# 384 bytes left free behind the attention's buffers of a fused attention, gating and Fourier kernel

## The chip, the cores and the metric

The kernel runs on one core of one Trainium2 chip. The metric is the device time of one execution in microseconds (us); the time before is the median of three runs. A core has TensorE (PE in the profile; its weight loads stand in a row of their own as PEld), VectorE (DVE), ScalarE (ACT), GpSimd (POOL) and SyncE (SP), which issues most of the transfers. Its on-chip memory SBUF has 128 partitions, and a tile takes the same byte offsets in each of them. This document is about those offsets.

## The reference

Three layers follow each other, for a batch of 4 sequences of 768 tokens with 384 channels (8 heads of 48).

```python
# 1: linear attention with a decay for every channel, for each batch and head
for t in range(S):
    state = alpha[:, :, t, :, None] * state + einsum('bhd,bhe->bhde', k[:, :, t], v[:, :, t])
    y[:, :, t] = einsum('bhd,bhde->bhe', q[:, :, t], state)
# 2: spatial gating, x is y by token
h = gelu(x @ w_in)                          # 384 -> 1024
u, v = h[..., :512], h[..., 512:]
v_n = (v - mean(v)) / sqrt(var(v) + 1e-6) * g_ln
v_s = einsum('ts,bsd->btd', w_sg, v_n) + b_sg[None, :, None]
x1 = x + (u * v_s) @ w_out                  # 512 -> 384
# 3: Fourier mixing over tokens and channels, then two dense products
u = x1 + real(fft(fft(x1, axis=1), axis=2))
un = (u - mean(u)) / sqrt(var(u) + 1e-6)
out = u + relu(un @ w_ch1) @ w_ch2          # 384 -> 1536 -> 384
```

## The kernel before

**Staging.** The program has two parts. In the first one (`phase1`, up to about 370 us) each sequence passes the attention in six chunks of 128 tokens and then the gating layer; the attention of the next sequence is worked in between the steps of the gating layer of this one. In the second one (`phase2`, from about 370 us) each sequence passes the two large dense products, with the Fourier mixing of the next one in between. The order of steps on each engine is written out by hand in tables (`P1_ORDER`, `P2_AT` and others), and every engine walks through it alone, with semaphores between the engines.

**The dense products.** Nearly all of TensorE's work is in them. Each factor is kept as a high and a low part in the type `F32R`, and a product is three passes: high by high, high by low, low by high. One pass is one matmul with a weight load of 128 columns (4 bytes x 128 = 512 bytes in each partition) and a moving operand of 384 columns (1536 bytes), in the v half of the first product 512 columns (2048 bytes). The helper `product` (its matmul is L1315) issues the passes; `tile_products` (L1321, L1322, L1325) issues those of the output products and puts a semaphore wait ahead of the three matmuls of L1325. In the code's names, "stationary" is the operand that is loaded:

- v half: stationary `x`, moving `w_in`. u half: stationary `w_in`, moving `x`.
- spatial product: stationary `vn`, moving `w_sg`. Its output product: stationary `gated` (`gs`), moving `w_out`.
- hidden product of the second part (step "h"): stationary `w_c1_0`, `w_c1_1`, `w_c1_2` (three tiles of the weights of 384 -> 1536, one for each 128 of the inputs, written `w_c` in the profile), moving `ut`. Nine matmuls: three for `w_c1_0`, three for `w_c1_1`, three for `w_c1_2`.
- output product of the second part (step "o"): stationary `hidden_hi` and `hidden_lo`, moving `w_c2` (also `w_c` in the profile). Nine matmuls: six of L1321 and L1322 in turn, then three of L1325.

**The placement.** `build` gives out SBUF by a cursor. It starts at byte 16512, and `region(nbytes)` rounds each request up to 32 bytes. Behind each other lie: the tiles of queries and of the Fourier folds (`at_q`), constants and small statistics, the weights (`at_w`, then `at_sg`), the attention's buffers (`at_akq`, then `at_att`), and then `at_yn` and all that follows it: `at_x` (the tiles `x`, later `ut`), `at_vn` (`vn`, in the second part staging of weights and `w_c1_2`), `at_vg` (`v_gelu`, later `hidden_lo`), `at_ug` (`u_gelu`, later `hidden_hi`), `gated`, `gs`, `x1_half` and the last tiles.

All tiles of the dense products are cut at steps of 512 bytes, so each tile has one offset modulo 512 for all of its slices. With the sizes in `build`, the cursor stands at 33632 = 65 x 512 + 352 for `at_w`, and `w_in`, `w_out`, `w_sg`, `w_c1_0`, `w_c1_1` and `w_c2` all lie at 352 modulo 512. `at_yn` stands at 139232 = 271 x 512 + 480, and `x`, `ut`, `vn`, `gs`, `hidden_hi`, `hidden_lo` and `w_c1_2` all lie at 480. `w_c1_2` is placed in the region of `vn`, not in that of the weights:

```python
w_c1 = [place(f"w_c1_{n}", [P, 2, F2], F32R, at_w + n * 8 * F2 if n < KD - 1 else at_vn + 4 * PIECE)
        for n in range(KD)]
```

Of the kernel before, what the change touches and what calls it, by code (L numbers as in the profile page):

```python
# [23 lines left out]
P = 128  # L24
B, H, S, D = 4, 8, 768, 48
DM = H * D
# [9 lines left out]
G = H // 2  # L36
PP = 2 * D
# [144 lines left out]
def build(nc, akq, v_in, w_first, w_second, g_ln, b_sg, tab_ch, tab_seq, constants_in, rows_in, x1_dram, out):  # L182
    with ExitStack() as ctx:
# [6 lines left out]
        def region(nbytes):  # L190
            at = cursor[0]
            cursor[0] += (nbytes + 31) // 32 * 32
            return at
# [35 lines left out]
        raw_bytes = (4 * NR + 31) // 32 * 32  # L229
        at_akq = region(raw_bytes + 2 * 4 * DM)  # L230
        at_v = at_akq + raw_bytes
        at_att = region(2 * 2080 + 4 * 4 * G * P + 4 * DM + 8 * G * P + 3 * 4 * G * PP + 32)
        at_yn = region(4 * NT * DM)

        def attention_set(at_raw, at, tag):
# [1567 lines left out]
```

## Time and profile before

| | us |
|---|---|
| median of 3 runs | 709.14 |
| lowest, highest | 708.25, 710.12 |
| the profiled execution, device time | 709.82 |
| its span, first to last instruction | 708.0 |

The span is 1.8 us shorter than the device time of the same execution. The profile gives for each engine the time in which it was busy, groups of instructions with the same line and operands, the stretches of a timeline, and the chain of work that ended last. The duration of a matmul in it reaches from its start to its modelled end and overlaps with the next one; the pace of TensorE is read from the distance of two starts. The start of the weight load that belongs to the next matmul falls together with the start of a matmul, within 0.01 us.

### The profile page before, as it was taken

How to read it: one execution, taken by the hardware profiler on the slowest of the kernel's cores; microseconds unless marked ns; L12 is line 12 of the kernel's file. 1: busy time of each engine (PE TensorE's matmuls, PEld its weight loads, DVE VectorE, ACT ScalarE, POOL GpSimd, SP SyncE). 2: the span in 40 equal slices, each digit the busy share in tenths (PEclk: the TensorE clock that was granted, in tenths of full speed). 3: DMA queues.
4: the chain of work that ended last, by engine and by line, in shares of the span. 5: the costliest groups of instructions: out<-in, count | busy, mean ns of one | idle time of the engine just before them, and what ended most of it. 6: DMA issues, size and time to landing. Idle time of an engine off the chain costs nothing.

```text
span 708.0 us, 13500 instructions
## 1 busy us (share of the span) xinstructions
PE 698.4 (99%) x5572; PEld 671.9 (95%) x5572; DVE 447.0 (63%) x877; ACT 201.2 (28%) x386; POOL 80.8 (11%) x125
## 2 busy tenths in 40 slices
PE   8999999999999999999999999999999999999998
PEld 7789999899998999989989999999999999999998
DVE  7999888877888669669587735481734626331212
ACT  2565110441123311244326221242222422222111
POOL 1022000310003000150213103010300201000000
PEclk9999999999999999999999999999999999999999
DMA  9787232313322133241356221020300200000000
GB/s 271 231 207 168 62 103 73 97 51 90 97 73 63 52 90 97 63 152 45 112 154 206 77 73 41 3 72 28 112 2 34 67 0 33 0 33 1 16 19 34
DMA packets 21358, 56.69 MB, mean 80 GB/s; under 512 B 2404, under 2 KB 14824, under 8 KB 21304
## 3 DMA queue, kind: packets, MB, share of 16 engines
q1 hardware_dynamic: 18104, 44.53, 20.2%
q0 software_dynamic: 3056, 11.26, 6.1%
q8 instruction: 40, 0.66, 0.4%
q10 hardware_dynamic: 144, 0.13, 0.1%
q14 instruction: 14, 0.11, 0.0%
HBM read 46.45 MB, written 9.46 MB: 79 GB/s over the span
## 4 chain that ended last, share of the span: by engine, by line
PE 89%; DVE 7%; DMA 2%; issue 1%; POOL 0%; SPq 0%; ACT 0%; DVEq 0%
PE bank L1315 52%; PE bank L1321 9%; PE bank L1325 9%; PE bank L1322 9%; PE bank L1347 3%; PE bank L1370 2%; PE bank L1362 2%; PE bank L1628 1%; DMA decay_k_q_b<-in_akq 1%; PE bank L1355 1%; DMA u_new_early<-x_scratch,mirrored_rows 1%; PE bank L1614 1%; PE bank L1340 1%; PE bank L1492 1%; DVE rev_b L1002 1%
## 5 line engine op out<-in xcount | busy, mean ns | idle before, releaser
L1315 PE MATMUL bank<-ut_hi,w_c 128*128 128x384 f32 x576 | 164.0, 341 | 0.0
L1262 DVE SCALAR_TENSOR_TENSOR hidden_lo<-bank,hidden_hi 128x384 fp32r<-128x384 f32 x96 | 53.3, 555 | 160.0 <-ACT hidden_hi L938 159.8
L1315 PEld LDWEIGHTS bank<-ut_hi,w_c 128*128 128x128 f32 x576 | 105.7, 188 | 0.5 <-issue 0.5
L938 ACT ACTIVATE hidden_hi<-bank 128x384 fp32r<-128x384 f32 x96 | 47.1, 490 | 202.6 <-PE bank L1315 202.5
L1315 PE MATMUL bank<-ut_lo,w_c 128*128 128x384 f32 x288 | 96.9, 336 | 0.0
L1321 PE MATMUL bank<-w_c_hi,hidden_hi 128*128 128x384 f32 x258 | 87.5, 339 | 0.0
L1322 PE MATMUL bank<-w_c_lo,hidden_hi 128*128 128x384 f32 x258 | 87.4, 339 | 0.0
L1315 PE MATMUL bank<-w_sg_hi,vn_hi 128*128 128x384 f32 x192 | 66.0, 344 | 0.0
L1315 PE MATMUL bank<-w_sg_lo,vn_hi 128*128 128x384 f32 x192 | 64.9, 338 | 0.0
L1315 PE MATMUL bank<-w_sg_hi,vn_lo 128*128 128x384 f32 x192 | 64.9, 338 | 0.0
L1325 PE MATMUL bank<-w_c_hi,hidden_lo 128*128 128x384 f32 x258 | 59.2, 338 | 0.0
L1315 PEld LDWEIGHTS bank<-ut_lo,w_c 128*128 128x128 f32 x288 | 54.3, 188 | 0.0
L887 ACT CAST gated_hi<-gated 128x384 fp32r<-128x384 f32 x32 | 16.4, 513 | 112.9 <-DVE gated L1164 112.9
L1321 PEld LDWEIGHTS bank<-w_c_hi,hidden_hi 128*128 128x128 f32 x258 | 48.5, 188 | 0.0
L1322 PEld LDWEIGHTS bank<-w_c_lo,hidden_hi 128*128 128x128 f32 x258 | 48.5, 188 | 0.0
L1325 PEld LDWEIGHTS bank<-w_c_hi,hidden_lo 128*128 128x128 f32 x258 | 46.8, 188 | 0.0
L1315 PEld LDWEIGHTS bank<-w_sg_hi,vn_hi 128*128 128x128 f32 x192 | 36.1, 188 | 0.8 <-issue 0.2
L1315 PEld LDWEIGHTS bank<-w_sg_lo,vn_hi 128*128 128x128 f32 x192 | 36.1, 188 | 0.0
L1315 PEld LDWEIGHTS bank<-w_sg_hi,vn_lo 128*128 128x128 f32 x192 | 36.1, 188 | 0.0
L1315 PE MATMUL bank<-x_hi,w_in_hi 128*128 128x384 f32 x96 | 33.3, 347 | 0.4 <-ACT v_gelu L856 0.4
L1321 PE MATMUL bank<-w_out_hi,gated_hi 128*128 128x384 f32 x96 | 33.2, 346 | 0.3 <-DVE x_half L1110 0.3
L1315 PE MATMUL bank<-x_lo,w_in_hi 128*128 128x384 f32 x96 | 32.5, 338 | 0.0
(239 smaller groups left out, 1355.9 us busy)
## 6 DMA issues: line engine op xcount, KB each, us to landing
decay_k_q<-in_akq SPq DMA_DIRECT2D x19, 673.8 KB, 4.7
x_scratch<-x_half SPq DMA_DIRECT2D x8, 579.0 KB, 4.0
out_tiles<-u_kept SPq DMA_DIRECT2D x24, 192.0 KB, 2.0
values<-in_v SPq DMA_DIRECT2D x18, 192.0 KB, 4.6
x_quarters<-x_scratch SPq DMA_DIRECT2D x16, 168.9 KB, 2.9
raw_first_a<-in_w_first SPq DMA_DIRECT2D x3, 768.0 KB, 7.9
raw_first_b<-in_w_first SPq DMA_DIRECT2D x3, 768.0 KB, 6.9
raw_weights_b<-in_w_second SPq DMA_DIRECT2D x3, 768.0 KB, 7.7
```

Of the source, the lines that this page charges most:

```text
L887: nc.scalar.copy(gs[0][:, i % 3, :], gt[:]).then_inc(ghi_done, 1)
L938: nc.scalar.activation(hid[0][:, i % 4, :], HB[i % 2][:, 0:HS], ACT.Relu).then_inc(hhi_done, 1)
L1002: nc.vector.tensor_tensor_scan(rev[:, NA - 2::-1], raw[:, NA - 1:0:-1], resets[:, NA - 1:0:-1], 1.0, ALU.mult, ALU.add).then_inc(rev_done, 1)
L1262: nc.vector.scalar_tensor_tensor(out=hid[1][:, i % 4, :], in0=HB[i % 2][:, 0:HS], scalar=0.0, in1=f32(hid[0][:, i % 4, :]), op0=ALU.max, o ...
L1315: ins = nc.tensor.matmul(dst, a, c, start=start and n == 0, stop=stop and n == len(passes) - 1)
L1321: nc.tensor.matmul(dst, hi, w[0], start=start, stop=False)
L1322: nc.tensor.matmul(dst, hi, w[1], start=False, stop=False)
L1325: ins = nc.tensor.matmul(dst, lo, w[0], start=False, stop=stop)
L1340: ins = nc.tensor.transpose(ky[:, g * P:g * P + PR], keys[:, g, :], ident[0:PR, 0:PR])
L1347: ins = nc.tensor.matmul(sc[j][:, g * P:(g + 1) * P], keys[at, g, :], queries[at, g, :], start=True, stop=True)
L1362: ins = nc.tensor.matmul(ky[q, g * PP:(g + 1) * PP], queries[:, g, q], state[:, g, :], start=start, stop=last, skip_group_check=True)
L1370: ins = nc.tensor.matmul(ky[q, h * D:(h + 1) * D], scores[:, g, h % 2, q], values[:, h * D:(h + 1) * D], start=start and h == 0, stop=last ...
```

## The change

One request grows by 384 bytes. Nothing is placed in them.

```diff
         at_akq = region(raw_bytes + 2 * 4 * DM)
         at_v = at_akq + raw_bytes
-        at_att = region(2 * 2080 + 4 * 4 * G * P + 4 * DM + 8 * G * P + 3 * 4 * G * PP + 32)
+        at_att = region(2 * 2080 + 4 * 4 * G * P + 4 * DM + 8 * G * P + 3 * 4 * G * PP + 32 + 384)
         at_yn = region(4 * NT * DM)
```

Every tile from `at_yn` on lies 384 bytes higher than before: `at_yn` is at 139616 = 272 x 512 + 352, and with it `x`, `ut`, `vn`, `gs`, `hidden_hi`, `hidden_lo` and `w_c1_2` lie at 352 modulo 512, the offset of the weights. The tiles ahead of it stay. The number of instructions, their order on each of the five engines, their shapes and their waits are the same in both kernels. As 384 is three times 128, no tile's offset modulo 128 changes.

## Rows read from the trace of the kernel before

**Rows 1.** The page, part 1: busy time of each engine, share, instructions.
```profile
PE 698.4 (99%) x5572; PEld 671.9 (95%) x5572; DVE 447.0 (63%) x877; ACT 201.2 (28%) x386; POOL 80.8 (11%) x125
```

**Rows 2.** Groups by line and form: out<-in, shape, count | busy us, mean ns | idle.
```profile
L1315 PE MATMUL bank<-ut_hi,w_c 128*128 128x384 f32 x576 | 164.0, 341 | 0.0
...
L1315 PE MATMUL bank<-ut_lo,w_c 128*128 128x384 f32 x288 | 96.9, 336 | 0.0
L1321 PE MATMUL bank<-w_c_hi,hidden_hi 128*128 128x384 f32 x258 | 87.5, 339 | 0.0
...
L1315 PE MATMUL bank<-w_sg_hi,vn_hi 128*128 128x384 f32 x192 | 66.0, 344 | 0.0
...
L1315 PE MATMUL bank<-x_hi,w_in_hi 128*128 128x384 f32 x96 | 33.3, 347 | 0.4 <-ACT v_gelu L856 0.4
L1321 PE MATMUL bank<-w_out_hi,gated_hi 128*128 128x384 f32 x96 | 33.2, 346 | 0.3 <-DVE x_half L1110 0.3
...
L1315 PE MATMUL bank<-w_in_hi,x_hi 128*128 128x512 f32 x72 | 29.5, 409 | 0.8 <-DVE x_lo L1116 0.4 <-DVE w_in_lo L986 0.3
```

**Rows 3.** Windows of two stretches: us, busy and instructions by engine, PEclk, DMA, GB/s.
```profile
70.00:360.00 290.00, 287.81 (x2690) 272.51 (x2689) 225.06 (x446) 76.54 (x152) 35.69 (x58) 1.00 0.27 82
...
600.00:700.00 100.00, 100.00 (x577) 99.77 (x577) 25.36 (x49) 19.54 (x39) 0.37 (x1) 1.00 0.03 12
```

**Rows 4.** Waits of TensorE over the span, the longest of twelve.
```profile
PE bank L1336 <- DVE state_decayed L1278: 1.7, 1, 1.7
```

**Rows 5.** The chain that ended last, 641 to 668 us: start, us, what.
```profile
641.86 1.57 PE bank L1315 x9
643.43 0.18 PE bank L1321
644.49 0.53 PE bank L1325 x3
645.01 1.57 PE bank L1315 x9
...
667.13 1.57 PE bank L1315 x9
```

**Rows 6.** Timeline of the weight loads of one hidden product: start, us, line, operands.
```profile
601.60 0.19 PEld L1315 LDWEIGHTS bank<-ut_lo,w_c 128*128 128x128 f32 x1
601.77 0.36 PEld L1315 LDWEIGHTS bank<-ut_hi,w_c 128*128 128x128 f32 x2
602.12 0.19 PEld L1315 LDWEIGHTS bank<-ut_lo,w_c 128*128 128x128 f32 x1
602.29 0.37 PEld L1315 LDWEIGHTS bank<-ut_hi,w_c 128*128 128x128 f32 x2
602.65 0.19 PEld L1315 LDWEIGHTS bank<-ut_lo,w_c 128*128 128x128 f32 x1
602.82 0.19 PEld L1315 LDWEIGHTS bank<-ut_hi,w_c 128*128 128x128 f32 x1
602.99 0.19 PEld L1321 LDWEIGHTS bank<-w_c_hi,hidden_hi 128*128 128x128 f32 x1
603.17 0.19 PEld L1322 LDWEIGHTS bank<-w_c_lo,hidden_hi 128*128 128x128 f32 x1
```

**Rows 7.** The same view of the last hidden product of the program.
```profile
698.58 0.19 PEld L1315 LDWEIGHTS bank<-ut_lo,w_c 128*128 128x128 f32 x1
...
699.10 0.19 PEld L1315 LDWEIGHTS bank<-ut_lo,w_c 128*128 128x128 f32 x1
...
699.63 0.19 PEld L1315 LDWEIGHTS bank<-ut_lo,w_c 128*128 128x128 f32 x1
...
700.15 0.19 PEld L1322 LDWEIGHTS bank<-w_c_lo,hidden_hi 128*128 128x128 f32 x1
```

**Rows 8.** Instructions on the weights' tiles: two splits on VectorE, ns min/median/max.
```profile
L986 DVE TENSOR_TENSOR w_c_lo<-raw_weights_c,w_c_hi x1: 1758/1758/1758, 383.9 to 383.9; 128x1536 fp32r<-128x1536 f32 x1
...
L986 DVE TENSOR_TENSOR w_c_lo<-raw_weights_d,w_c_hi x1: 1758/1758/1758, 386.2 to 386.2; 128x1536 fp32r<-128x1536 f32 x1
```

## The prediction

> **What bounds the kernel now.** I read the profile from the outside in. First the busy times: TensorE is busy for 698.4 of 708.0 us, and the next engine, VectorE, for 447.0 [rows 1]. Then the waits of TensorE: twelve kinds, of which the longest is 1.7 us [rows 4]. So there is next to no waiting to be won or lost, and a change of the time has to come from the pace at which matmuls follow each other. The windows say the same by stage: between 600 and 700 us TensorE is busy for all 100.00 us at a granted clock of 1.00, which is the 2.4 GHz level, and in the first part, between 70 and 360 us, for 287.81 of 290 us at the same clock [rows 3]. VectorE has 65 us of slack in that first part (290 - 225.06) and 75 of 100 us late in the second one, and the transfers take 0.27 and 0.03 of their engines. Small changes there are covered.
>
> Next, who sets the pace. Groups by form give the counts, one row for one pass of each kind [rows 2]. Hidden products: 576 + 288 = 864 matmuls. Output products of the second part: another 864 (12 x 2 steps x 4 sequences x 9; the 258 of L1321 and as many of L1322 and L1325, and 90 that go through L1315). Spatial product 3 x 192 = 576, u half 3 x 96 of w_in, the gating's output product 3 x 96, v half 3 x 72 of 512 columns. (The profile names the moving operand first, so the row of 96 with x_hi,w_in_hi is the u half.) Together 864 + 864 + 576 + 288 + 288 + 216 = 3096 dense matmuls.
>
> The chain that ended last gives the pace, since its pieces have no gap between them: from one hidden product to the one eight rounds later it is 667.13 - 641.86 = 25.27 us, and a round is 18 matmuls, so 25.27 / 144 = 175.5 ns for one [rows 5]. The stream alone is 384 columns at 2.4 GHz, 160 ns. About 15 ns of each matmul are thus something else, 3096 x 15 = 46 us in all. That is the only pot large enough to matter here. The load of the next weights starts with the stream (a load at 602.65 us, the one after it at 602.82) [rows 6], so the two read SBUF side by side in every matmul, and where they lie relative to each other could be what these 15 ns are. This is the one way in which the change can reach the time.
>
> **The change part by part.** It adds, removes and moves no instruction and no wait. What it costs or brings is a number of nanoseconds for each dense matmul, times how many see another pair of offsets. The trace of before has no kernel with all tiles at 352, but it has both kinds of pairs side by side, because w_c1_2 lies in the region of vn. In a hidden product the moving operand ut is at 480. The weights of the first six matmuls (w_c1_0 and w_c1_1) are at 352: unequal. Those of the last three (w_c1_2) are at 480: equal, which is what the change makes of all. Since a load runs beside the stream before it, the pair that counts is a stream and the next weights: beside the three streams of w_c1_0 run three unequal loads, beside those of w_c1_1 two unequal ones and the first of w_c1_2, and beside those of w_c1_2 two of its own and the first of hidden_hi (480), all equal.
>
> The loads mark the starts. The load of the second matmul of each group of three starts with the stream of the first one, and these stand at 601.60, 602.12 and 602.65 us, and the same mark of the output product behind it at 603.17 [rows 6]. So the groups of three take 0.52 us (w_c1_0, unequal), 0.53 us (w_c1_1, unequal) and 0.52 us (w_c1_2, equal). One step of these rows is 0.01 us, or 3 ns for one matmul, so one look can't tell a small effect. The last hidden product of the program, 97 us later, has 698.58, 699.10, 699.63 and 700.15 us: again 0.52, 0.53, 0.52 [rows 7]. Two groups with unequal pairs stand at the two sides of the equal one, and one of them has its time to the last digit. Equal pairs do not remove the 15 ns: 0.52 / 3 is 173 ns, and not 160.
>
> The term: zero, taken because the group of w_c1_0 is the nearest thing to what most products have now, and it equals the group of w_c1_2, which is nearest to what they get. Its bounds, both ends kept: downward, if the mean of the round (175.5 ns) fell to the pace of the equal group (173.3 ns), 2.2 ns each. Four pairs of each hidden product are equal already, and one of each output product (w_c2 at 352 beside the load of w_c1_0 at 352), 5 x 96 = 480 in all, so 3096 - 480 = 2616 change: 2616 x 2.2 = 5.8 us less. Upward, if everything ran at 0.53 us for three, the longest of these readings and that of L1325 as well [rows 5], against 0.52, 3.3 ns each: 2616 x 3.3 = 8.6 us more. I keep the 512-column passes in at the same price, for want of a row of their own with equal offsets; they are 216 of the 2616.
>
> Here a rule of the Trainium skill stands against the trace. The rows show 175.5 ns from start to start for 384 columns [rows 5]. The Trainium skill, page "TensorE: Matmul & The Clock Gate", section "Back-to-back issue gap", gives columns / 2.4 + 2.5 ns for one warm matmul behind another, which is 162.5 ns for 384; the trace doesn't agree. If the offsets were all that stands between the two, the sum by that page would be an estimate of 2616 x 13 = 34 us less, about 675 us. The equal group at 0.52 us for three speaks against that [rows 6, 7], and the sum doesn't use it.
>
> From the other side, the Trainium skill, page "TensorE: Matmul & The Clock Gate", section "Step-by-step: what each phase is for", says that TensorE reads SBUF through two independent ports, one for the streaming operand and one for the weight load. By it the relative place of the two doesn't matter and there is nothing for this change to win; equal and unequal groups of 0.52 us agree with it [rows 6].
>
> **All other tiles that move.** VectorE and ScalarE read and write tiles that lie 384 bytes higher (x, vn, gated, hidden). For two operands at equal and unequal offsets there is a pair of rows: the split of the second weights from raw_weights_c (at 480, its outputs at 352) and from raw_weights_d (at 352, in the old place of w_out, its outputs at 352) takes 1758 ns both times [rows 8]. Cost nothing. If an operation did become slower, TensorE's slack in waiting is what counts: VectorE's own idle time of 65 and 75 us covers some per cent of 447.0 us. Transfers move the same bytes to the same partitions; the tiles they fill keep their offset modulo 128. Cost nothing, and covered by a DMA share of 0.27 and less [rows 3].
>
> **Sum.** 708.0 us span + 0 = 708.0, and with the 1.8 us around the span 709.8 us for the profiled execution. That execution was 0.7 us above the median of 709.14 us, so against the median I predict 709.1 us.
>
> **The rivals.**
> Rival 1, faster: equal offsets do help. For it speaks the one difference in the chain: a hidden product, in which four of nine pairs are equal, takes 1.57 us, and the output product behind it, in which it is one of nine, takes 645.01 - 643.43 = 1.58 us [rows 5]. If those 0.01 us came from the three equal pairs more, each would save about 3.3 ns, and 2616 of them 8.6 us. Against it: the output product has a semaphore wait inside, ahead of L1325, the hidden product has none, and the group of w_c1_0 is unequal and just as fast as the equal one. By the 2.2 ns of above this rival gives 709.1 - 5.8 = 703.3 us; its own spread is 700.5 to 707.
>
> Rival 2, slower: a load and a stream that start together at one offset modulo 512 go through the same part of a row at the same time, and collide where they passed each other before. The place is every dense product. For w_c1_2 at 480 on 480 this would already show and doesn't. But no product before has 352 on 352. It occurs just once in a round: the last matmul of L1325 streams w_c2 (352) while the first w_c1_0 (352) is loaded, and the group of three that holds it takes 0.53 us and not 0.52 [rows 5]. The price at that reading is 3.3 ns a matmul, 709.1 + 8.6 = 717.7 us, with a spread of 711 to 720; the result can be told from no change from 0.8 ns a matmul on (2.1 us / 2616). Against it: the group of w_c1_1 shows 0.53 us as well without any such pair, so 0.53 is more likely where the last digit falls or a hiccup at a fixed distance.
>
> Rival 3, the change does nothing that its name suggests, because what matters lies in bits above 512 or not in SBUF at all. That gives the same time as my forecast and is counted with it; it would be told apart only by what the pace does in single products.
>
> **How the numbers follow.** A measurement of this kernel can tell about 0.3%, or 2.1 us, from no change. No change 0.75 (with rival 3), spread 707.2 to 711.2. Rival 1 0.13, rival 2 0.12. The range has to leave out no more than 0.2. From 704.5 to 713.5 it holds all of the first case, and about a third of each rival (0.04 and 0.04): 0.83. The rivals' own times, 703.3 and 717.7, lie outside, with the 0.17 that is left. Faster by over 0.3%: 0.13. Within 0.3%: 0.75. Slower: 0.12.
>
> **What would show it.** In the profile of the changed kernel, the distance between hidden products eight rounds apart should be 25.27 us again within 0.05, and the groups of three of a hidden product 0.52, 0.53, 0.52. Should rival 1 hold, the groups of w_c1_0 and w_c1_1 and the output product get shorter and the group of w_c1_2 stays. Should rival 2 hold, the group of w_c1_2 gets longer as well, since it turns from 480 on 480 into 352 on 352. The prediction fails if a stream that starts at 352 differs from one at 480 when its weights lie there too; if the 175.5 ns hold a part that depends on both addresses in a way that two neighbouring groups don't show; or if TensorE starts to wait in the first part, for VectorE or for a transfer into a moved tile, by more than 2 us together.

## The result and the profile after

| | before | after |
|---|---|---|
| median, us | 709.10 (4 runs) | 701.94 (4 runs) |
| lowest to highest, us | 708.25 to 710.12 | 701.23 to 702.71 |
| ratio to before | | 0.9897, 95% interval 0.9885 to 0.9910 |
| span of the profiled execution, us | 708.0 | 699.4 |

The changed kernel is 1.0% faster, 7.2 us by the medians. The forecast of no change, 709.1 us, was wrong, and its range of 704.5 to 713.5 doesn't hold the time. What the text called rival 1 came nearest: 703.3 us was its own figure.

The page's part 1 of the changed kernel answers to [rows 1].

```profile
PE 690.4 (99%) x5572; PEld 665.0 (95%) x5572; DVE 447.1 (64%) x877; ACT 201.3 (29%) x386; POOL 82.8 (12%) x125
```

The instructions are as many as before, and VectorE and ScalarE are as busy as before (447.0 and 447.1 us on VectorE). Of the three, only TensorE has become shorter, by 8.0 us of the 8.6 by which the two profiled spans differ. Its longest wait is unchanged, and of those of before one of 0.9 us is gone:

```profile
PE bank L1336 <- DVE state_decayed L1278: 1.7, 1, 1.7
...
PE bank L1325 <- DVE gated_lo L1102: 0.9, 1, 0.9
```

The second line is of before alone. All waits listed add up to 6.5 us before and 5.7 us after. The kernel with a gap of 256 bytes further below has the time of before and doesn't have this wait either, so it is not what the change won.

The pace has changed. This is the chain that ended last (start, us, what), the place that [rows 5] shows of before:

```profile
652.28 0.52 PE bank L1325 x3
652.80 1.56 PE bank L1315 x9
...
655.92 1.56 PE bank L1315 x9
...
659.04 1.56 PE bank L1315 x9
...
687.12 1.56 PE bank L1315 x9
```

Eleven rounds of a hidden and an output product take 687.12 - 652.80 = 34.32 us, 3.120 us for one and 173.3 ns for each of its 18 matmuls. Before, eight rounds took 25.27 us, 3.159 us for one. That is 0.039 us less in a round, and 96 rounds give 3.7 us. The hidden product went from 1.57 to 1.56 us, the output product from 1.58 (by the round 3.159 - 1.57 = 1.59) to 3.12 - 1.56 = 1.56 us. The output product's three matmuls of L1325 went from 0.53 to 0.52. 173.3 ns is 416 cycles at 2.4 GHz, in every group. The starts of the weight loads of one hidden product show it again, beside [rows 6]:

```profile
655.76 0.19 PEld L1315 LDWEIGHTS bank<-ut_lo,w_c 128*128 128x128 f32 x1
...
656.28 0.19 PEld L1315 LDWEIGHTS bank<-ut_lo,w_c 128*128 128x128 f32 x1
...
656.80 0.19 PEld L1315 LDWEIGHTS bank<-ut_lo,w_c 128*128 128x128 f32 x1
...
657.32 0.19 PEld L1322 LDWEIGHTS bank<-w_c_lo,hidden_hi 128*128 128x128 f32 x1
```

The groups of three take 0.52, 0.52 and 0.52 us, where they took 0.52, 0.53 and 0.52. So one hidden product, read this way, shows 0.01 us of a change that is worth 7 us in the whole kernel.

The first part gained too. In the windows of both kernels between 70 and 360 us, TensorE starts 2713 matmuls now and 2690 before [rows 3]:

```profile
70.00:360.00 290.00, 288.58 (x2713) 274.29 (x2712) 228.82 (x457) 77.14 (x153) 37.05 (x60) 1.00 0.29 87
```

How much each part gained is read from the start of the first hidden product, before and after:

```profile
373.02 0.42 PE L1315 MATMUL bank<-ut_hi,w_c 128*128 128x384 f32 x1
...
368.55 0.42 PE L1315 MATMUL bank<-ut_hi,w_c 128*128 128x384 f32 x1
```

From there to the end of the span it is 335.0 us before and 330.9 us after, 4.1 us less. This part repeats well: in the kernels with gaps of 256 and 128 bytes below it is 335.0 and 330.9 us again. The first part differs more between profiled executions: its end lies at 373.0 us before and at 371.2 with the gap of 256, at 368.5 us after and at 370.0 with the gap of 128. It gained too, but by an amount that these rows give only roughly.

### The profile page after: what moved, and what is told of

Same layout as the page of the kernel before. It is cut to its first block, busy times and chain, and to the rows that moved or that the text cites. A ratio compares the mean times of both kernels' runs of the same rounds, so it can differ in the third digit from the quotient of the medians.

```text
span 699.4 us, 13500 instructions
## 1 busy us (share of the span) xinstructions
PE 690.4 (99%) x5572; PEld 665.0 (95%) x5572; DVE 447.1 (64%) x877; ACT 201.3 (29%) x386; POOL 82.8 (12%) x125
## 4 chain that ended last, share of the span: by engine, by line
PE 92%; DVE 5%; issue 1%; DMA 1%; SPq 0%; DVEq 0%
PE bank L1315 54%; PE bank L1321 9%; PE bank L1325 9%; PE bank L1322 9%; PE bank L1347 3%; PE bank L1370 2%; PE bank L1362 2%; PE bank L1614 1%; PE bank L1628 1%; PE bank L1355 1%; PE bank L1340 1%; PE bank L1492 1%; DMA decay_k_q<-in_akq 1%; DVE rev_b L1002 1%; DVE w_in_lo L986 0%
## 5 line engine op out<-in xcount | busy, mean ns | idle before, releaser
L1315 PE MATMUL bank<-ut_hi,w_c 128*128 128x384 f32 x576 | 162.5, 338 | 0.0
L1325 PE MATMUL bank<-w_c_hi,hidden_lo 128*128 128x384 f32 x258 | 58.6, 334 | 0.0
L1325 PEld LDWEIGHTS bank<-w_c_hi,hidden_lo 128*128 128x128 f32 x258 | 46.0, 188 | 0.0
L1315 PE MATMUL bank<-x_hi,w_in_lo 128*128 128x384 f32 x96 | 32.2, 335 | 0.0
```

Source lines behind the costliest of these rows:

```text
L1315: ins = nc.tensor.matmul(dst, a, c, start=start and n == 0, stop=stop and n == len(passes) - 1)
L1325: ins = nc.tensor.matmul(dst, lo, w[0], start=False, stop=stop)
```

## The experiments

Two kinds of kernels ran. In the first kind the gap of the change has another size, or one tile is moved, and the whole kernel is timed. In the second kind TensorE runs blocks of 54 matmuls alone on tiles at chosen offsets, and the pace is read from the trace of its one execution, behind its first 18 matmuls, in which the steps fall from 320 to 173 ns. Below, "distance" is the offset of the streamed operand minus that of the loaded one. Theory 1 stood first: equal offsets modulo 512 remove a collision between a stream and a load. Its rivals: a smaller modulus; 480 as a bad place by itself; reads and writes of other engines; the exact place of the tiles. Three more came up on the way. Theory 1b: each pair of a stream and the load that runs beside it, that of the next matmul, has its own price by its distance modulo 256. Theory 4: TensorE runs at 173.3 ns in a settled order of reads, and each change of distance throws it out for some 25 ns. Theory 5: a settled order holds at distances at which a disturbed one doesn't come back.

### Another size of the gap: 128 and 256 bytes

```diff
-        at_att = region(2 * 2080 + 4 * 4 * G * P + 4 * DM + 8 * G * P + 3 * 4 * G * PP + 32 + 384)
+        at_att = region(2 * 2080 + 4 * 4 * G * P + 4 * DM + 8 * G * P + 3 * 4 * G * PP + 32 + 128)
```

> The gap is 128 bytes instead of 384, so the moved tiles lie at 96 modulo 512 and the weights at 352: a distance of 256. Theory 1 (a load and a stream that lie at one offset modulo 512 don't hold each other up, any other distance does): about 709, as before. Theory 2 (the distance matters only modulo 256, or only 480 is a bad place): about 702. Theory 3 (offsets modulo 512 don't matter, the time hangs on the exact place of the tiles): anything between.

Measured: 702.46 us, 0.9902 of before (0.9886 to 0.9919). The data lie 256 bytes from the weights modulo 512, and the gain is there all the same. So the change's own wording, one offset modulo 512, asks for too much: modulo 256 is enough.

> The gap is 256 bytes: moved tiles at 224, weights at 352, a distance of 384 (or -128). Theory 1: about 709. If only 480 is a bad place for the data: about 702. If the sign of the distance matters (data ahead of or behind the weights): another time than that of the kernel before, between 702 and 720.

Measured: 708.92 us, 1.0001 of before (0.9991 to 1.0011). 384 is 128 modulo 256, the distance of before, and the time is that of before.

### Everything at 480 instead of 352

```diff
+        region(128)
         at_w = region(2 * 4 * (KD * FF + KV * DM))
```

> The change, and 128 bytes more ahead of the weights: weights and data all lie at 480 modulo 512, where the data lay in the kernel before. Theory 1 (equal offsets are what counts): 702, as the changed kernel. Rival (352 is a better place than 480 for the data, whatever the weights' place): 709 or more.

Measured: 702.67 us, 0.9903 of before (0.9887 to 0.9920). The data lie at 480 modulo 512 as in the kernel before, and the weights have been brought there. The place of the data by itself is not the cause.

### Matmuls alone, one distance for each block

The core of the kernel; the blocks differ in the tiles' offsets:

```python
for name, at, _, cols in BLOCKS:
    for r in range(ROUNDS):
        for m in range(9):
            ins = nc.tensor.matmul(bank[k % 4][:, 0:cols], loads[at][:, m % 2, :],
                                   streams[name][:, m % (2 if cols == 384 else 1), :], start=m == 0, stop=m == 8)
        k += 1
```

> No part of the reference is computed: only 24 blocks of 54 matmuls (three-pass type, 384 columns, in products of nine, banks in turn) with nothing else running, the loaded operand at 0 modulo 512 and the streamed one at 0, 32, ... 480, then some pairs at 352 and at 480, then 512 columns. Theory 1: 173.3 ns from start to start where both offsets are equal, about 175.5 ns everywhere else. Rival (other engines' reads and writes take part in the collision): 173.3 ns in all blocks, since nothing else runs. Rival (absolute place): the block with both at 480 is slow and the one with both at 352 is fast.

This is its timeline, cut into windows of one block each (a window begins with the last matmul of the block before it, so that from one row's start to the next there are 54 steps). In order the rows are for distances of 32, 64, 96, 128, 160, 192 and 224 bytes with the loads at 0:

```profile
26.57 9.70 PE L63 MATMUL bank<-load_at_stream_at,load_at 128*128 128x384 f32 x55
35.93 9.70 PE L63 MATMUL bank<-load_at_stream_at,load_at 128*128 128x384 f32 x55
45.29 9.87 PE L63 MATMUL bank<-load_at_stream_at,load_at 128*128 128x384 f32 x55
54.82 9.84 PE L63 MATMUL bank<-load_at_stream_at,load_at 128*128 128x384 f32 x55
64.33 9.88 PE L63 MATMUL bank<-load_at_stream_at,load_at 128*128 128x384 f32 x55
73.87 9.77 PE L63 MATMUL bank<-load_at_stream_at,load_at 128*128 128x384 f32 x55
83.30 9.72 PE L63 MATMUL bank<-load_at_stream_at,load_at 128*128 128x384 f32 x55
```

32 and 64: (35.93 - 26.57) / 54 = 173.3 ns, and the same for the next one. 96: 9.53 / 54 = 176.5. 128: 9.51 / 54 = 176.1. 160: 9.54 / 54 = 176.7. 192: 9.43 / 54 = 174.6. From 256 on the series repeated: 173.3 at 320, where 64 had it, and 176.7 at 352, where 96 had it. Theory 1 missed here: it had 175.5 ns everywhere but at 0. Nothing else ran on the core, and the blocks differ in the place of their operands alone, so the loss arises between TensorE's own two reads: the rival with other engines falls. A pair with both at 352 took 173.3 ns, and one with both at 480 the same behind its first three steps (185, 176 and 182 ns), so the rival of the absolute place falls a second time.

The v half's 512 columns lose more. Loads at 0 with the stream at 0, and at 128:

```profile
224.99 12.45 PE L63 MATMUL bank<-ide_load_at_stream_at,load_at 128*128 128x512 f32 x54
...
237.05 12.99 PE L63 MATMUL bank<-ide_load_at_stream_at,load_at 128*128 128x512 f32 x55
```

The last matmul of each lasts 0.39 us, so the steps are (12.45 - 0.39) / 53 = 227.5 ns and (12.99 - 0.39) / 54 = 233.3 ns: 6 ns, where 384 columns lose 2.7. The first of the two includes some ten uneven steps; behind them it settles:

```profile
227.30 9.91 PE L63 MATMUL bank<-ide_load_at_stream_at,load_at 128*128 128x512 f32 x43
```

That is (9.91 - 0.39) / 42 = 226.7 ns, or 544 cycles for 512 columns, where 384 columns take 416. Both are 32 cycles more than the columns.

### Gaps of 64, 192 and 32 bytes

> The gap is 64 bytes: data minus weights is 192. Where data stream beside a load of weights (hidden product and u half, 1152 matmuls) stream minus load is 192, at which the block of matmuls alone took 174.6 ns; where weights stream beside a load of data it is 64, at 173.3 ns. Theory 1b: 702 + 1152 x 1.3 ns = 703.5. If only 0 modulo 256 is free of collisions: 707 or more.

Measured: 703.12 us, 0.9918 of before (0.9901 to 0.9934).

> The gap is 192 bytes: data minus weights is 320, or 64 modulo 256; the reverse of a gap of 64. Now the 1728 matmuls with 384 columns of weights streamed (and 216 of 512) have 192. Theory 1b: 702 + 1944 x 1.3 ns = 704.5. If only 0 modulo 256 is free of collisions: 707 or more.

Measured: 705.82 us, 0.9955 (0.9941 to 0.9969).

> The gap is 32 bytes: data minus weights is 160, so stream minus load is 160 or 96, which took 176.7 ns each in the block of matmuls alone, against 176.0 at 128. Theory 1b: slower than before, 709 + 2616 x 0.7 ns = 711. If the collisions fall with the distance from 128: 708.

Measured: 710.06 us, 1.0020 (1.0010 to 1.0029). The order of the three is the expected one, and a gap of 32 bytes is even slower than none, as the blocks at 96 and 160 said. The gap of 192 lost 1.3 us more than its price, and not where theory 1b puts it. The chain of that kernel:

```profile
657.06 1.59 PE bank L1315 x9
...
660.21 1.59 PE bank L1315 x9
...
691.68 1.59 PE bank L1315 x9
```

A round is 34.62 / 11 = 3.147 us. The output product, whose pairs lie 192 apart, takes 3.15 - 1.59 = 1.56 us, the pace of the changed kernel. The hidden product, whose pairs lie 64 apart and, at `w_c1_2`, 0 apart, is 0.03 us longer. Neither distance costs anything in a block of its own; what it has is a change of distance, as theory 4 would have it; that this is the cause is argued, not shown. With the gap of 64 it is the hidden product too that is longer, 1.57 us, there at 192 as expected. The full set for the kernel, by data minus weights:

| gap, bytes | data minus weights, mod 256 | us | ratio to before |
|---|---|---|---|
| 0 (before) | 128 | 709.1 | 1 |
| 32 | 160 | 710.06 | 1.0020 |
| 64 | 192 | 703.12 | 0.9918 |
| 128 | 0 | 702.46 | 0.9902 |
| 192 | 64 | 705.82 | 0.9955 |
| 256 | 128 | 708.92 | 1.0001 |
| 384 (the change) | 0 | 701.94 | 0.9897 |

The table isn't symmetric: with 64 and 192 the streams of data beside loads of weights and the streams of weights beside loads of data change roles.

### The pattern of before, alone

```python
("beside_equal", [(128, 0), (0, 128)]),          # offset of the load, offset of the stream
("own_equal", [(0, 0), (128, 128)]),
("as_before", [(0, 128)] * 6 + [(128, 128)] * 3 + [(128, 0)] * 9),
("one_of_nine", [(0, 0)] * 8 + [(128, 0)])
```

> No part of the reference is computed: 15 blocks of 54 matmuls. Theory 1b (a stream and the load that runs beside it, that of the next matmul, hold each other up where stream minus load modulo 256 is between about 96 and 192 bytes): beside_equal (each matmul's own two operands 128 apart, those side by side in time equal) 173.3 ns; own_equal (the reverse) 176.0 ns. Rival (a matmul and its own weights): the other way round. as_before (the offsets of a hidden and an output product of the kernel before): about 174.9 ns for the first nine and 175.7 for the others, and if the cost comes in lumps, a group of three with unequal pairs can take 520 ns. one_of_nine: one pair of nine apart, 173.6. Then one distance for each block: 48 and 64 at 173.3, 80 between, 96 and 112 near 176.5, 176 near 175.5, 192 at 174.6, 208 near 174. vector_busy_equal: 173.3 if VectorE takes no part, more if its reads and writes do.

The block as_before repeats the offsets of [rows 5] and [rows 6]: six unequal matmuls, three equal, nine of the output product. Timeline of TensorE:

```profile
44.00 1.75 PE L71 MATMUL bank<-as_before_stream,as_before_load_far 128*128 128x384 f32 x9
45.59 1.21 PE L71 MATMUL bank<-as_before_stream_far,as_before_load 128*128 128x384 f32 x6
46.64 0.68 PE L71 MATMUL bank<-as_before_stream_far,as_before_load_far 128*128 128x384 f32 x3
47.16 1.75 PE L71 MATMUL bank<-as_before_stream,as_before_load_far 128*128 128x384 f32 x9
```

From start to start: output product 45.59 - 44.00 = 1.59 us, six unequal matmuls 1.05, three equal ones 0.52, hidden product 1.57, a round 47.16 - 44.00 = 3.16 us. The kernel before has 1.58 to 1.59, 1.05, 0.52, 1.57 and 3.16 (0.52 + 0.53 = 1.05 in [rows 6]). TensorE alone, with no wait, no other engine and no transfer, gives the same within 0.01 us. The output product's extra 0.01 to 0.02 us is therefore not its semaphore wait, which this block doesn't have.

The other blocks of it, in order distances of 48, 64, 80, 96, 112, 176, 192 and 208, then 0 and 128 with VectorE adding tiles of 384 columns all the while:

```profile
61.43 9.61 PE L71 MATMUL bank<-by_fortyeight_stream,by_fortyeight_load 128*128 128x384 f32 x54
70.87 9.53 PE L71 MATMUL bank<-by_sixtyfour_stream,by_sixtyfour_load 128*128 128x384 f32 x54
80.24 9.53 PE L71 MATMUL bank<-by_eighty_stream,by_eighty_load 128*128 128x384 f32 x54
89.60 9.70 PE L71 MATMUL bank<-by_ninetysix_stream,by_ninetysix_load 128*128 128x384 f32 x54
99.14 9.52 PE L71 MATMUL bank<-by_hundredtwelve_stream,by_hundredtwelve_load 128*128 128x384 f32 x54
108.50 9.66 PE L71 MATMUL bank<-by_seventysix_stream,by_seventysix_load 128*128 128x384 f32 x54
118.00 9.71 PE L71 MATMUL bank<-by_ninetytwo_stream,by_ninetytwo_load 128*128 128x384 f32 x54
127.55 9.70 PE L71 MATMUL bank<-y_twohundredeight_stream,by_twohundredeight_load 128*128 128x384 f32 x54
137.09 9.53 PE L71 MATMUL bank<-vector_busy_equal_stream,vector_busy_equal_load 128*128 128x384 f32 x54
146.45 9.67 PE L71 MATMUL bank<-or_busy_apart_stream_far,vector_busy_apart_load 128*128 128x384 f32 x54
```

VectorE makes no difference: 9.36 us from 137.09 to 146.45 is 173.3 ns. Most expectations for single distances missed. 48 took 9.44 us, 174.8 ns, where 173.3 was expected, while 64 and 80 took 173.4. 112 took 9.36 us, 173.3 ns, between two slow distances. 192 took 176.9 ns here and 174.6 before, and 208 took 176.7 where about 174 was expected. `one_of_nine` took 7.93 us for five nines (from 53.32 to 61.25 us), 176.2 ns where 173.6 was expected; the next kernel takes this up. And neither way of pairing explains the alternating blocks. Matmuls whose stream matched the load beside it in time took 176.7 ns, those whose stream matched their own load 175.3 ns (both read between the blocks' first and last starts), and neither 173.3. Theory 1b, that only the two side by side count, falls as a full account.

### Odd pairs in a settled stretch

> No part of the reference is computed: 15 blocks of 54 matmuls alone. Odd loads: eight of nine pairs at distance 0 and the ninth load 256 bytes off (odd_load_quarter): 173.3 ns as undisturbed, if only the distance modulo 256 counts; 128 bytes off (odd_load_eighth): 176.1 as in the run before; the ninth stream 128 off, or three loads of nine: 175 to 177 by theory 4, 173.6 and 174.5 by theory 1b. turns_quarter (0 and 256 in turn): 173.3. The blocks apart_... have distance 192 throughout and differ in whether slices 512 and 1536 bytes apart take turns, and in 8192 bytes between the tiles: 176.7 for one slice each and 174.6 for both taking turns, if that is why the two earlier blocks at 192 differ; half_...: 176.0 in both.

One load of nine 256 bytes off, against one of nine 128 bytes off. A row's "far" matmul is the odd one, and the first and the last row of each block are five nines apart:

```profile
38.03 0.33 PE L73 MATMUL bank<-odd_load_quarter_stream,dd_load_quarter_load_far 128*128 128x384 f32 x1
...
45.84 0.33 PE L73 MATMUL bank<-odd_load_quarter_stream,dd_load_quarter_load_far 128*128 128x384 f32 x1
...
47.40 0.34 PE L73 MATMUL bank<-odd_load_eighth_stream,odd_load_eighth_load_far 128*128 128x384 f32 x1
...
55.33 0.34 PE L73 MATMUL bank<-odd_load_eighth_stream,odd_load_eighth_load_far 128*128 128x384 f32 x1
```

256 bytes: 7.81 us for five nines, 1.56 us for one, undisturbed. 128 bytes: 7.93 us, 1.586 us for one, 176.2 ns for a matmul. One odd load cost about 26 ns, ten times what a pair costs where all are 128 apart. With three loads of nine odd the pace was 174.1 ns, and with one odd stream as well, behind its first nine: about 7 ns for nine. All six blocks at distance 192 took 173.3 ns here, whatever slices took turns and whatever lay between the tiles; so none of these explains why 192 had been slow twice. What differed was the block ahead of them.

### What came before counts

> No part of the reference is computed: 18 blocks of 54 matmuls alone. Theory 5 (a settled order of reads holds at distances where a disturbed one doesn't come back by itself): 192 behind a settled block (a_ninetytwo) 173.3 ns, 192 behind a block at 128 (b_ninetytwo) 174.6 to 176.7; 224 the same way 173.3 and 173.7 or more; 0, 32 and 64 behind a block at 128 (b_zero, d_zero, f_thirtytwo, e_sixtyfour) come back to 173.3 within a few matmuls. Rival (something else in the place of the tiles set the three readings at 192 apart): both blocks at 192 alike. beside_equal and own_equal, now each behind a settled block: if only the pair side by side in time counts, beside_equal is 173.3; if only a matmul's own pair, own_equal is; if both, neither is, as before (176.7 and 175.3).

Timeline of the first blocks behind the settled one, 54 steps from start to start; their distances are 192, 128, 192, 0, 224 and 128:

```profile
37.95 9.52 PE L69 MATMUL bank<-a_ninetytwo_stream,a_ninetytwo_load 128*128 128x384 f32 x54
47.31 9.66 PE L69 MATMUL bank<-a_half_stream_far,a_half_load 128*128 128x384 f32 x54
56.81 9.59 PE L69 MATMUL bank<-b_ninetytwo_stream,b_ninetytwo_load 128*128 128x384 f32 x54
66.24 9.52 PE L69 MATMUL bank<-b_zero_stream,b_zero_load 128*128 128x384 f32 x54
75.60 9.54 PE L69 MATMUL bank<-c_twentyfour_stream,c_twentyfour_load 128*128 128x384 f32 x54
84.98 9.67 PE L69 MATMUL bank<-c_half_stream_far,c_half_load 128*128 128x384 f32 x54
```

Distance 192 behind a settled block: 9.36 us, 173.3 ns. The same distance behind a block at 128: 66.24 - 56.81 = 9.43 us, 174.6 ns, to its end. Behind it, distance 0 is back at 9.36 us at once. So the pace at 192 hangs on what TensorE ran before, and at 0, 32 and 64 it came back to 173.3 ns within a few steps in every block. This is what theory 5 expected for 192, though the 176.9 ns that the same distance took behind a block at 176 shows a third pace there, of which the theory says nothing. For 224 it was wrong: the block behind a settled one took 9.38 us (84.98 - 75.60), and the one behind a block at 128 took 9.38 us as well. The alternating blocks gave 176.7 and 175.3 ns again.

### One tile moved, in the kernel

```diff
-        w_c1 = [place(f"w_c1_{n}", [P, 2, F2], F32R, at_w + n * 8 * F2 if n < KD - 1 else at_vn + 4 * PIECE)
+        w_c1 = [place(f"w_c1_{n}", [P, 2, F2], F32R, at_w + n * 8 * F2 if n < KD - 1 else at_vn + 4 * PIECE + 128)
```

> The changed kernel with one weight tile, w_c1_2, 128 bytes higher (480 modulo 512 while all else of the dense products lies at 352). Four pairs of each of 96 hidden products are then 128 apart. Theory 1b (each pair of a stream and the load beside it has its own price, 2.7 ns): 702 + 96 x 4 x 2.7 ns = 703.0. Theory 4 (TensorE runs at 173.3 ns in a settled order of reads, and every change of distance throws it out for some 25 ns, as in the block with one pair of nine apart): two changes of distance in each hidden product, 702 + 96 x 30 to 50 ns = 705 to 707.

The row `x_mid` behind the tile moves along with it. Measured: 702.78 us, 0.9913 (0.9896 to 0.9930), 0.8 us above the changed kernel. The intervals of the two overlap, so the time alone doesn't show a loss; the chain does:

```profile
657.55 1.57 PE bank L1315 x9
...
688.82 1.56 PE bank L1315 x9
```

A round takes 31.27 / 10 = 3.127 us and not 3.120. The block with three odd loads of nine gave the same 9 x (174.1 - 173.3) = 7 ns. From the first hidden product (368.95 us) to the end (701.1 us) it is 332.2 us, 1.3 more than in the changed kernel, where theory 1b has 1.0. Theory 4, with 25 ns for each change of distance, would have some 3 to 5 us more and falls for this pattern. It holds for one odd load alone, and a loss of its size stands in the kernel with the gap of 192.

> The kernel before with w_c1_2 at 352 modulo 512, where its other weights lie, so that no product has the equal pairs on which the prediction's reading of one product rested. Theory 1b: the four equal pairs are lost, 709 + 96 x 3 x 2.7 ns = 709.8. Theory 4: two changes of distance less in each product, 709 or a little under. The reading in the prediction (unequal pairs cost nothing): 709.0.

Here `w_c1_2` of the kernel before was moved by 384 bytes, to 352 (and `x_mid` with it). Measured: 708.93 us, 0.9997 of before (0.9988 to 1.0007). The chain shows what the time can't:

```profile
657.12 1.59 PE bank L1315 x9
...
688.79 1.59 PE bank L1315 x9
```

A hidden product without its equal pairs takes 1.59 us and not 1.57, and a round 31.67 / 10 = 3.167 us and not 3.159. So the equal pairs in the kernel before were worth 0.02 us in their product, and over half of that was given back in the output product behind it. From the first hidden product (371.55 us) to the end (707.6 us) it is 336.0 us, 1.0 more than before, where theory 1b has 0.8; the first part hides it in the time of the whole. The prediction's control was not a clean one.

## Why the prediction was wrong

**What bounds the kernel: right.** TensorE's pace was the only pot, its waits were worth nothing, and the load beside the stream was the one way in. Blocks with TensorE alone show a gain of the measured size; the 15 ns above 160 did shrink, though only to 13.3. By this pace the 3096 dense matmuls are 543 us of TensorE's 698.4, so they are a little over three quarters of TensorE's work and not nearly all of it; what the other matmuls gained or lost was not measured by itself.

**The price: wrong; the count: open.** The step that failed is "the term: zero, taken because the group of w_c1_0 ... equals the group of w_c1_2". It took two groups of three matmuls as two samples of two kinds of pairs (both unequal groups stand ahead of the equal one, not at its two sides). The runs put 2.7 ns for 384 columns in place of the zero. Three things made that comparison blind. Most of the cost of unequal pairs comes in lumps of about 8 ns, one in five matmuls: in the block at 128 the steps went 176, 181, 176, 174, 174, 175, 181 ns. Where a lump falls depends on the pairs before it: of the two unequal groups of a hidden product the first had none and the second one (0.52, then 0.53). And the rows have steps of 0.01 us, 3.3 ns for one of three, more than the whole effect. The rows over longer stretches were at hand: a round of 3.159 us against six times 0.52, 3.12 us. That difference, 39 ns, is what a round gained, and the text had it as the lower bound (2.2 ns a matmul, 5.8 us). There it slipped once more: 39 ns spread over all 18 matmuls of a round is 2.2 ns, but it then charged only the 13 that change, which makes 3.0 ns each, 2616 x 3.0 = 7.8 us and 701.3 us. Measured 701.94.

**Rival 1: right in sign and near in size.** It gave 703.3 us by 2.2 ns for each of 2616 matmuls; measured 701.94. By the blocks, 2.7 ns for 2400 of them and 6 ns for the 216 of 512 columns is 6.5 + 1.3 = 7.8 us, against 7.2 measured. In blocks the 512-column passes, kept in "at the same price", cost more than twice as much. Rounds give 3.7 us of it in the second part, and the rows of the whole second part 4.1, which leaves some 3.1 to 3.5 us for the first; the blocks' prices would put 3.1 + 1.3 = 4.4 there. The count of 2616 takes it that only the pair side by side in time matters, which the alternating blocks don't bear out, so part of the agreement may be luck. The argument against rival 1, the semaphore wait inside the output product, was refuted by the block that has the same 1.59 us without a wait.

**Rival 2: wrong.** 352 on 352 is no worse than 480 on 480: 173.3 ns in either, and 701.94 against 702.67 us for the kernel.

**Rival 3: wrong, half of it.** The bits above 256 don't matter where 256 off was tried (173.3 ns at an odd load, 702.46 us for the kernel), but the ones below do.

**The other tiles: right.** VectorE's busy time moved by 0.1 us of 447.0, and TensorE alone shows an effect of this size.

**The two rules.** The Trainium skill, page "TensorE: Matmul & The Clock Gate", section "Step-by-step: what each phase is for", speaks of two independent read ports; the blocks with nothing else running differ by 2.7 ns for 384 columns and by 6 ns for 512 by distance alone, so the two reads do meet somewhere, and the measurement decides. The settled order takes 173.3 ns for 384 columns. The Trainium skill, page "TensorE: Matmul & The Clock Gate", section "Back-to-back issue gap", has columns / 2.4 + 2.5 ns for the gap of a single warm matmul, an estimate of 162.5 ns for 384; no block here came down to it.

**The chances.** 0.13 for faster was too low for a rival whose figure stood in the rows of the round. The evidence against it was one product at the resolution of the display.

**What stays open.** Where in the chip the two reads meet; why 112 bytes is clean between 96 and 128; why one odd load of nine costs 26 ns and three odd ones 7; why 48 bytes is slow behind a disturbed block, and what else sets the pace at 192; and which pairing counts, since neither did alone. A load lasts 188 ns (its mean in the kernel before) and a step 173, so each load reaches into the next stream, and both pairings may count; that is argued, not shown.

## What to carry to other kernels

In a kernel whose TensorE never waits, lay the loaded and the streamed operands of matmuls at the same offset modulo 256 bytes (in blocks 32 and 64 bytes of distance did as well, 48 didn't, and 96 and 160 were among the worst; in the kernel gaps that left 64 or 192 bytes kept only a part of the gain); it costs a few hundred bytes of gap and gave 1.0% here. Read a pace over many matmuls in a row, 50 or a whole round, before comparing two kinds of operands: an effect of 1 to 2% comes in lumps, and neighbouring groups of three hide it. A mixed pattern inside a kernel is no control for a uniform one; a small kernel with TensorE alone gave the pace of the whole kernel within 0.01 us a product, and showed that no other engine is needed for the loss.

## What the runs showed that was not expected

- The settled step of 384 columns is 173.3 ns, 416 cycles, for hundreds of matmuls in a row; 512 columns take 226.7 ns, 544 cycles. Both are the columns and 32 cycles.
- Only the distance modulo 256 counts at 128 (176.1 ns at 128 and at 384), and an odd load 256 bytes off is not seen at all.
- At 192 bytes there are three paces, 173.3, 174.6 and 176.9 ns, for the same instructions; behind a settled block it was the first, behind one at 128 the second. A gap of 192 bytes in the kernel landed in between (705.82 us), a gap of 32 made it slower than no gap (710.06 us).
